# Single roots for the last two blocks, stores between the last moves, and one softmax moved ahead of an x2 split

**Profile.** How to read it: one execution, slowest core, us unless ns; L and a number is a source line. 1 busy time by engine, 2 the same in 40 slices (tenths; PEclk the granted TensorE clock), 3 DMA queues, 4 the chain that set the end, 5 groups by cost and what they waited for, 6 DMA issues and landing times.

```text
span 976.0 us, 14650 instructions
## 1 busy us (share of the span) xinstructions
PE 942.0 (97%) x5334; PEld 832.4 (85%) x5334; DVE 643.0 (66%) x1064; ACT 521.4 (53%) x910; POOL 136.2 (14%) x170
## 2 busy tenths in 40 slices
PE   7979999999999999999999999999999999999986
PEld 4656787887899999999999999999888788888865
DVE  3777886776778654544678877678465776666631
ACT  3654654555465442433546555555677776666631
POOL 4314401101115510000062101010000000000000
PEclk9999999999999999999999999999999999999999
DMA  9747636536153513131453726430511245161442
GB/s 259 225 151 216 184 135 192 162 142 190 46 188 114 185 59 114 65 114 49 165 207 130 243 91 206 141 119 30 197 33 44 49 113 136 37 155 37 102 97 64
DMA packets 103847, 126.61 MB, mean 130 GB/s; under 512 B 8160, under 2 KB 84320, under 8 KB 103776
## 3 DMA queue, kind: packets, MB, share of 16 engines
q1 hardware_dynamic: 98320, 109.28, 36.5%
q0 software_dynamic: 4736, 15.73, 4.7%
q10 hardware_dynamic: 720, 0.66, 0.3%
HBM read 77.41 MB, written 37.75 MB: 118 GB/s over the span
## 4 chain that ended last, share of the span: by engine, by line
PE 78%; DVE 8%; issue 4%; DMA 3%; ACT 3%; SPq 2%; POOL 2%; DVEq 0%; ACTq 0%; POOLq 0%
PE psum L947 10%; PE psum L950 10%; PE psum L949 10%; PE psum L385 8%; PE psum L386 7%; PE psum L387 7%; PE psum L983 6%; PE psum L986 6%; PE psum L985 6%; PE psum L840 3%; PE psum L874 2%; PE psum L864 2%; PE psum L853 2%; DMA w_raw<-weights 1%; SPq L690 1%
## 5 line engine op out<-in xcount | busy, mean ns | idle before, releaser
L947 PE MATMUL psum<-xo_hi,w_hi 128*128 128x384 f32 x560 | 194.5, 347 | 6.0 <-DVE xo_lo L1620 2.1
L950 PE MATMUL psum<-xo_hi,w_lo 128*128 128x384 f32 x560 | 187.9, 336 | 0.0
L949 PE MATMUL psum<-xo_lo,w_hi 128*128 128x384 f32 x560 | 187.8, 335 | 0.0
L947 PEld LDWEIGHTS psum<-xo_hi,w_hi 128*128 128x128 f32 x560 | 105.5, 188 | 12.5 <-DVE xo_lo L1620 3.4
L949 PEld LDWEIGHTS psum<-xo_lo,w_hi 128*128 128x128 f32 x560 | 105.6, 189 | 0.6
L950 PEld LDWEIGHTS psum<-xo_hi,w_lo 128*128 128x128 f32 x560 | 105.4, 188 | 0.0
L1161 ACT ACTIVATE xo_hi<-b 128x768 fp32r<-128x768 f32 x84 | 70.6, 846 | 63.6 <-PE psum L986 51.9
L1514 DVE TENSOR_TENSOR xo_lo<-b,xo_hi 128x768 fp32r<-128x768 f32 x84 | 80.1, 955 | 34.1 <-ACT xo_hi L1161 33.9
L385 PE MATMUL psum<-w_out_hi,ln_t_hi 128*128 128x512 f32 x192 | 75.7, 394 | 7.1 <-DVE ln_t_lo L1751 7.1
L1634 DVE TENSOR_TENSOR psum<-psum,p_buf 128x384 f32<-128x384 f32 x48 | 27.1, 565 | 75.2 <-PE psum L950 75.2
L385 PE MATMUL psum<-w_in_hi,x_hi 128*128 128x512 f32 x192 | 75.3, 392 | 0.2
(11 more groups left out here) (139 smaller groups left out, 2024.4 us busy)
## 6 DMA issues: line engine op xcount, KB each, us to landing
act_dram<-act_buf SPq DMA_DIRECT2D x48, 384.0 KB, 2.4
b<-act_dram SPq DMA_DIRECT2D x48, 384.0 KB, 4.7
ln_t<-z SPq DMA_DIRECT2D x80, 128.0 KB, 3.0
kq_buf<-k_t SPq DMA_DIRECT2D x32, 192.0 KB, 2.7
kq_buf<-q_t SPq DMA_DIRECT2D x64, 96.0 KB, 3.0
q_dec<-q_t SPq DMA_DIRECT2D x32, 192.0 KB, 2.5
w_raw<-weights POOLq DMA_DIRECT2D x12, 512.0 KB, 4.4
x_dram<-x_tile SPq DMA_DIRECT2D x4, 1536.0 KB, 6.0
```

Source lines behind the costliest of these rows:

```text
L947: pe.matmul(dst, hi[:, cols], xo_hi[:, i, kc, :], start=i in (P1, P7) and kc == 0, stop=False, skip_group_check=True)
L949: pe.matmul(dst, hi[:, cols], xo_lo[:, i, kc, :], start=False, stop=False, skip_group_check=True)
L950: mm = pe.matmul(dst, lo[:, cols], xo_hi[:, i, kc, :], start=False, stop=kc == HK - 1, skip_group_check=True)
```

**Old kernel.**

- time, median of 3 runs: 978.58 us (975.74 to 979.49)
- the profiled execution's own time: 977.8 us
- its span: 976.0 us
- granted TensorE clock, mean: 0.992
- TensorE busy: 942.0 us (97%)
- VectorE busy: 643.0 us (66%)
- ScalarE busy: 521.4 us (53%)
- share of TensorE in the chain that ended last: 78%
- DMA queue q1, share of the 16 DMA engines' span: 36.5%

**Reference program.**

```python
def _moe2_ref(x, w_in, w_out, g_ln):      # x 3072x512, w_in 512x1024, w_out 1024x512
    h = x @ w_in
    e = np.exp(h - np.max(h, axis=-1, keepdims=True))
    solu = h * (e / (np.sum(e, axis=-1, keepdims=True) + 1e-09))
    mu = np.mean(solu, axis=-1, keepdims=True)
    var = np.mean((solu - mu) ** 2, axis=-1, keepdims=True)
    ln = (solu - mu) / np.sqrt(var + 1e-06) * g_ln
    return (ln @ w_out).astype(np.float32)
```

**Patch.** In the fifth tile (t = 4) there is no further `h` to make after the second block, so the run-up branches were skipped from there on. The change gives those blocks an order of their own (`tail`, on ScalarE): the roots of the last tile's third and fourth block are made one by one, and VectorE inverts, normalises and turns each as it comes (`invert_one`), ahead of the low part of the fifth tile's last block. The scaling of an output stands between the two halves of the next block's rounding. On SyncE, the last tile's first four moves come first, then the store of the fifth tile's third block, then the other twelve moves. In the first tile, VectorE makes the softmax of the second tile's last block ahead of the low part of an `x2` operand.

```diff
             def stage_c(t):                      # SyncE
                 for j in range(3):
                     if (t, j) == (C_TILES - 2, 2):
-                        move_turned(t + 1)
+                        move_turned(t + 1, (0,))
                     store_out(t, j)
                 if t + 2 < C_TILES:
                     move_turned(t + 1)
+                elif t + 1 < C_TILES:
+                    move_turned(t + 1, (1, 2, 3))
...
+            def deviation_of_one(j):             # ScalarE
+                t, one = C_TILES - 1, slice(j, j + 1)
+                act.wait_ge(d_squared, (t - 1) * BLOCKS + j + 1)
+                act.activation(std[:, one], squares_sum[:, one], ACT.Sqrt,
+                               bias=eps_col[:], scale=1.0 / F2).then_inc(pair_std_ready, 1)
...
                 for j in range(BLOCKS):
+                    if not run_up_of(t, j):
+                        tail(t, j)
+                        continue
...
+            def tail(t, j):
+                if (t, j) == (C_TILES - 2, 2):
+                    deviation_of_one(2)
+                    square_solu(*LAST_BLOCK)
+                    deviation_of_one(3)
+                if (t, j) == LAST_BLOCK:
+                    scale_out(t, j - 1)
+                    return
+                ln_high(*next_block(t, j), 0)
+                scale_out(*((t, j - 1) if j else (t - 1, 3)))
+                ln_high(*next_block(t, j), 1)
...
+            def invert_one(j):                   # VectorE
+                n = 2 * (C_TILES - 2) + j
+                dve.wait_ge(pair_std_ready, n)
+                dve.reciprocal(rstd[:, j:j + 1], std[:, j:j + 1]).then_inc(pair_rstd_ready, 1)
...
                     turn_up(1, 1)
+                    take_up(1, 3)
                     x2_low(2, 1)
-                    take_up(1, 3)
                     row_max(2, 0)
...
                 for j in range(BLOCKS):
+                    if not run_up_of(t, j):
+                        if (t, j) == (C_TILES - 2, 2):
+                            for k in (2, 3):
+                                invert_one(k)
+                                turn_up(t + 1, k)
+                        if (t, j) != LAST_BLOCK:
+                            both_low(*next_block(t, j))
+                        continue
```

More of the change, by code:

```diff
@@ L682, in _, with move_turned @@
                 sp.wait_ge(x2_stored[s], DMA * 2 * B)
-            def move_turned(t):
-                for i in range(PARTS):
+            def move_turned(t, parts=range(PARTS)):
+                for i in parts:
                     sp.wait_ge(z_ready, BLOCKS * t)
@@ L1431, in stage_c @@
                         scale_out(t - 1, 3)
-                    if run_up_of(t, j):
-                        both_high(t, j)
-                    elif (t, j) != (C_TILES - 1, 3):
-                        both_high(*next_block(t, j))
[L1436 to L1448, removed]
+                    both_high(t, j)
+                    last_up = (t + 1, j + 1) if j < 3 else (t + 2, 0)
+                    square_solu(*last_up)
+                    if j % 2 == 0:
+                        deviation_of_pair(t + 1, j // 2)
+                    copy_h(*run_up_of(t, j), 0)
+                    if run_up_of(t, j) == LAST_BLOCK:
+                        both_high(*next_block(t, j))
+                    if j % 2 == 1 and t + 2 < C_TILES:
+                        x2_high(t + 2, j // 2)
+                    copy_h(*run_up_of(t, j), 1)
+                    exponent(*run_up_of(t, j))
+            def tail(t, j):
[9 more added lines that the diff above has]
+                ln_high(*next_block(t, j), 1)
             tiles(stage_c)
@@ L1733, in normalize @@
             def normalize(t, j):
-                dve.wait_ge(pair_rstd_ready, 2 * (t - 1) + j // 2 + 1)
+                dve.wait_ge(pair_rstd_ready, 2 * (t - 1) + (j if (t, j) == LAST_BLOCK else j // 2 + 1))
                 dve.tensor_scalar(solu[:, j % 2, :], solu[:, j % 2, :], mean[:, j:j + 1], rstd[:, j:j + 1], ALU.add,
@@ L1845, in stage_c @@
                 for j in range(BLOCKS):
-                    if run_up_of(t, j):
-                        both_low(t, j)
-                    elif (t, j) != LAST_BLOCK:
-                        both_low(*next_block(t, j))
[L1850 to L1863, removed]
+                    if not run_up_of(t, j):
[6 more added lines that the diff above has]
+                        continue
+                    both_low(t, j)
+                    if j % 2 == 0:
+                        invert_pair(t + 1, j // 2)
+                    turn_up(t + 1, j)
+                    row_max(*run_up_of(t, j))
+                    if run_up_of(t, j) == LAST_BLOCK:
+                        both_low(*next_block(t, j))
+                    if j % 2 == 1 and t + 2 < C_TILES:
+                        x2_low(t + 2, j // 2)
+                    take_up(*run_up_of(t, j))
             tiles(stage_c)
```

**Estimate beforehand.** TensorE, 97% busy, was taken to bound the kernel, leaving only its idle time to win. The terms 5.65 + 1.5 + 1.4 - 1.8 = 6.8 us took 978.6 to about 971.8 us, between 968.8 and 975.3.

**Outcome.** New time over old: 0.9974, so close to no change.

| | before | changed |
|---|---|---|
| time, median of 20 runs each | 979.12 us (975.74 to 980.7) | 976.28 us (973.67 to 980.19) |
| the profiled execution's own time | 977.8 us | 974.09 us |
| its span | 976.0 us | 972.3 us |
| TensorE busy | 942.0 us | 938.8 us |
| TensorE's waits from 650 us on | 7.1 us | 5.1 us |

The ratio is 0.9974, with a 95% interval from 0.9965 to 0.9983: by it the change made the kernel faster by about 2.5 us (the two medians lie 2.8 us apart), where 6.8 had been forecast.

The account below looks back on a forecast made before the run.

Parts of the forecast that it names:

- The first wait goes, and with it the slow stretch: TensorE at the last tile's first block: turns end 4.5 us earlier, saving the 4.05 us wait and 1.6 of slow matmuls, 5.65.
- About 1.4 us of new idling at the last tile's second block: Last tile's second block: SyncE holds moves 2 to 4 until an output is scaled, costing about 1.4 us of TensorE idling.
- The rival that the prediction named: Last tile's second block: moves queue until the store has landed, start near 952 us, 7.4 late; time 979 us; no separate chance.
- The output buffer comes free sooner: Last stage: the store between the moves frees the output buffer sooner, removing one of two short TensorE waits, 1.5 us.
- 0.4 at its fourth: Last tile's fourth block: SyncE's holding of moves 2 to 4 adds 0.4 us of new TensorE idling.
- The softmax ahead of the x2 split: Near 780 us: softmax no longer behind a 1.23 us subtraction and its operand wait; 1.4 us less of a 1.45 us wait.

**Why the kernel gained 2.5 us and not the 6.8 of the prediction.**

The main cause of the gain is that the last turn (VectorE's transpose that completes the last tile's `z`) ends 5.5 us earlier, 4.7 of them by the change: the roots no longer stand behind a scaling and a rounding on ScalarE, and the third block's no longer waits for the fourth's sum of squares. TensorE's wait at the last tile's first block fell by it from 4.05 to 0.69 us. The main cause of the shortfall that the runs show is the new order of SyncE: a store now stands in the DMA queue directly ahead of the second set of the last tile's moves (a set is the four DMAs that bring one block of `z` into `ln_t`), and SyncE issues both only once an output is scaled. That made a wait of 3.50 us at the last tile's second block where none had been and 1.4 had been forecast. With the sixteen moves together again and the store behind them, so that only the roots, the new order on ScalarE and VectorE, and the softmax differ from the kernel before, it took 973.74 us against 976.28 (ratio to the kernel before 0.9940 against 0.9974). The traces account for 0.8 of that 2.5 us, as the 3.50 us went but a wait of 2.58 for an output buffer came. The softmax was not tried alone, and what the single roots are worth in time is open: with one root for both blocks, ahead of the scaling and the rounding, the kernel took 976.00 us, the same.

- **"The first wait goes, and with it the slow stretch", 5.65 us.** Nearly right. The turns were forecast 4.5 us earlier and came 4.7 earlier by the change, but the first set of four moves then took 6.13 us from its first issue to ScalarE's first rounding instead of 4.77, because, with the turns earlier, the store of the block before had been issued only 1.76 us ahead of it. The wait went from 4.05 to 0.69 us, not to 0; the 1.6 us of half clock went. With the first set issued ahead of that store it took 4.76 us and no wait was left there; the second set, then behind two stores, came so late that TensorE waited 4.67 us for it.
- **"About 1.4 us of new idling at the last tile's second block".** This is the step that failed. The term was named for SyncE's hold alone, and it was mis-sized: the wait was 3.50 us, and 3.47 in a second trace. The hold came as the forecast had it: SyncE stood 3.4 us until the output was scaled. What the term left out is the store in front of the second set, which took 7.42 us from its first issue to the first rounding where a set with an empty queue takes 4.77. Without those 2.65 us the wait would have been about 0.9 us, an estimate from these three numbers. With the hold kept and only the store moved behind the second set, the wait vanished; with the store kept and no hold, in the old order on ScalarE, the set took 7.50 us but TensorE was late itself and did not mind. So hold and queue together made the wait. A kernel without the hold and with the store in front, on the changed order, was not tried.
- **The rival that the prediction named**, moves that queue behind the store until it has landed, named the right mechanism and too large a size: second block near 952 us, 7.4 us late. It restarted at 948.70. Moves start to flow while the store still runs: packets smaller than the store's 2 KB appear from 942.5 us on, and the store's go on until 945. It was not a lack of bandwidth either: the DMA engines moved only 18 GB/s from 940 to 942 us, and 211 from 944 to 946. The store itself starts slowly. In the kernel before, with nothing around it, one issued at 929.30 had 12 packets from 930 to 931 us, 5 in the next, and its other 111 from 932 to 935.
- **"The output buffer comes free sooner", 1.5 us.** Right: the 1.51 us wait at the third block is gone. Done alone on the old kernel, the store between the moves gave 1.1 us in the medians and 1.8 by the ratio (0.9982).
- **"0.4 at its fourth" block.** Did not come in the changed kernel; with the store behind the second set, the fourth block waited 1.32 us.
- **The softmax ahead of the x2 split, 1.4 us.** Right, nearly in size: the wait near 780 us, which the forecast read as 1.45, was 1.53 and is 0.28 us now, 1.25 less.
- **The rest.** The sizes that the traces show, 3.36 + 1.6 + 1.51 + 1.25 - 3.50, make 4.2 us, and from 757 us on the trace of the changed kernel is shorter by 4.6. The stretch ahead of that, in which nothing was changed, was 0.9 us longer in it; in the eight traces taken the same transposes start anywhere between 755.9 and 759.7 us. So the terms explain why 6.8 became about 4.2, and not why the medians differ by only 2.8. Part of it may be that the changed kernel's trace is of a run with little loss of clock: it had a mean granted clock of 0.996 and took 974.09 us, where the twenty runs have medians of 0.992 and 976.28 us, while the kernel before had 0.992 in its trace as in the fifteen runs of it timed later. Where the typical run loses its clock no trace shows, and this stays open.

The Trainium skill, "DMA: Bandwidth & Descriptors", section "Queues, rings and completion order", has a rule that bears on this: on each DMA engine, descriptors of one queue are taken in ring order. By that rule moves wait behind a store that was issued first, and the traces agree: the same 128 KB moves, four of them, took 4.8 us with nothing ahead, 7.4 to 7.8 directly behind one store and 8.9 behind two.

**What to carry to other kernels.**

An issue slot between urgent transfers is not free, even where the issuing engine has nothing else to do: a 256 KB store in the same queue delayed the moves directly behind it by 2.7 us (7.42 against 4.77). When an order on one engine is changed, look at what another engine's next instruction waits for: here the output was scaled behind a rounding that itself waited for a DMA, so SyncE's store, and all moves behind it, were held 3.4 us. And the worth of a part depends on the others: the store between the moves gained 1.1 us while TensorE came late to the first block, and cost time once it did not: without it the changed kernel took 2.5 us less in the medians, of which the waits in the traces show 0.8.

**What the runs showed of the hardware.**

In the last tile, TensorE's granted clock fell to 1.2 GHz behind waits of 3.83, 4.05 (in two kernels) and 4.67 us, and stayed at 2.4 GHz behind waits of 3.50, 3.47 and 2.58 us. Behind the two waits of equal length, 4.05 us, about eight matmuls ran slow in one trace and thirteen in the other, which is 1.6 and 2.6 us at 0.43 us steps instead of 0.23. So in these traces a wait that was cut from 4 to 3.5 us saved over a microsecond more than its length. It is not a rule of the length of one wait: in the first 80 us the mean granted clock of a stretch of 20 us fell to between 0.83 and 0.94 in every trace, with no single wait over 2.1 us there but the first, 4 us at the very start. In the slow stretches of the last tile a matmul of 512 columns came every 0.427 us. The Trainium skill, "TensorE: Matmul & The Clock Gate", section "Wait — 56ns, not 53.3ns?", states 426.7 ns start to start for 512 columns at the low clock, and the trace agrees.

SyncE's issue of a move took 0.6 to 0.8 us in the kernel before, all sixteen times. In the changed kernel it took 1.50 us for the third move behind a store in the first set and 1.82 in the second, and about 1 and 1.2 us for the fourth; with two stores ahead one took 2.63 us, and in a set whose store had been issued 3.3 us earlier none took over 0.66. So moves soon behind a store were also issued more slowly: the four of the second set took 3.4 us to the issue of the last, where it was 2.0 in the kernel before. That is about half of the 2.7 us by which the set came late. The other half is that the last of the four landed 4.0 us after its issue, where the fourth took 2.7 in the kernel before.
